# Shorter lags, the first output projection at the end of TensorE's slot, and plain fp32 in the first twelve slots

**Profiler page.** How to read it: one execution, slowest core, us unless ns; L and a number is a source line. 1 busy time by engine, 2 the same in 40 slices (tenths; PEclk the granted TensorE clock), 3 DMA queues, 4 the chain that set the end, 5 groups by cost and what they waited for, 6 DMA issues and landing times.

```text
span 1213.8 us, 15707 instructions
## 1 busy us (share of the span) xinstructions
PE 1185.5 (98%) x4609; PEld 808.5 (67%) x4609; DVE 1071.3 (88%) x1131; ACT 1081.3 (89%) x1325; POOL 665.5 (55%) x521
## 2 busy tenths in 40 slices
PE   8879899999999999999999999999999999999998
PEld 2667666666666666666666666666666666666665
DVE  2699999999999999999999999999999999999940
ACT  4478899999999999999999999999999999999963
POOL 0154555556556556655655565565566556556565
PEclk9879999999999999999999999999999999999999
DMA  8945343434433443343343343334433434433430
GB/s 299 347 131 149 94 97 98 98 98 98 97 101 94 105 97 97 97 98 101 95 103 97 97 97 97 100 96 104 97 97 97 97 97 98 104 97 98 98 82 16
DMA packets 68805, 132.42 MB, mean 109 GB/s; under 512 B 7785, under 2 KB 64937, under 8 KB 66857
## 3 DMA queue, kind: packets, MB, share of 16 engines
q0 software_dynamic: 29952, 51.13, 23.7%
q1 hardware_dynamic: 38824, 80.95, 17.8%
HBM read 23.42 MB, written 6.39 MB: 25 GB/s over the span
## 4 chain that ended last, share of the span: by engine, by line
PE 85%; DVE 3%; DMA 3%; issue 3%; POOL 3%; ACT 3%; SPq 0%; ACTq 0%; DVEq 0%; POOLq 0%
PE acc L552 26%; PE acc L494 12%; PE hid L524 7%; PE hid L525 7%; PE hid L526 7%; PE hid L479 7%; PE hid L478 7%; PE acc L499 3%; PE acc L497 3%; PE acc L496 3%; DMA g_lo<-work 2%; POOL g_neg L889 1%; PE acc L412 1%; PE hid L388 1%; DVE work L831 1%
## 5 line engine op out<-in xcount | busy, mean ns | idle before, releaser
L877 POOL TENSOR_TENSOR work<-work 128x960 f32<-128x960 f32 x208 | 372.1, 1789 | 185.2 <-DVE work L831 93.3
L552 PE MATMUL acc<-work,wout_sb 128*128 128x480 f32 x832 | 368.3, 565 | 0.0
L895 POOL DMA_DIRECT2D g_lo<-g_neg x208 | 183.9, 884 | 288.2 <-DMA g_lo<-work 274.8
L801 DVE TENSOR_TENSOR work<-work,hid 128x960 f32<-128x960 f32 x208 | 238.9, 1149 | 36.7 <-ACT work L635 33.7
L813 DVE SCALAR_TENSOR_TENSOR work<-work,coef_den 128x960 f32<-128x960 f32 x208 | 269.1, 1294 | 0.0
L831 DVE SCALAR_TENSOR_TENSOR work<-work,coef 128x960 f32<-128x960 f32 x208 | 252.3, 1213 | 16.9 <-ACT work L663 16.9
L806 DVE SCALAR_TENSOR_TENSOR work<-work,coef,hid 128x960 f32<-128x960 f32 x208 | 252.4, 1214 | 6.5
L660 ACT ACTIVATE work<-hid 128x960 f32<-128x960 f32 x208 | 205.3, 987 | 42.9 <-PE hid L526 42.9
L478 PE MATMUL hid<-q_att,aw_hi 113*128 113x480 f32 x416 | 224.5, 540 | 3.7 <-DVE work L806 3.7
L552 PEld LDWEIGHTS acc<-work,wout_sb 128*128 128x128 f32 x832 | 157.0, 189 | 102.4 <-issue 89.0
L635 ACT ACTIVATE work<-hid,coef 128x960 f32<-128x960 f32 x208 | 225.2, 1083 | 0.0
(11 more groups left out here) (104 smaller groups left out, 1180.0 us busy)
## 6 DMA issues: line engine op xcount, KB each, us to landing
g_lo<-work SPq DMA_DIRECT2D x208, 240.0 KB, 2.2
g_lo<-g_neg POOLq DMA_DIRECT2D x208, 240.0 KB, 3.2
outT<-y_out SPq DMA_DIRECT2D x26, 240.0 KB, 2.0
work<-v SPq DMA_DIRECT2D x6, 1024.0 KB, 7.1
work<-qT SPq DMA_DIRECT2D x12, 480.0 KB, 3.9
work<-kT SPq DMA_DIRECT2D x5, 1024.0 KB, 5.3
w_in_sb<-w_in SPq DMA_DIRECT2D x2, 1024.0 KB, 11.9
wout_sb<-w_out SPq DMA_DIRECT2D x2, 1024.0 KB, 8.9
```

Of the source, the lines that this page charges most:

```text
L552: mm = nc.tensor.matmul(acc2[:, 0:TILE], wout2_sb[:, 2 * po + c, :], rbuf[:, (j - LAG_OUT2) % R_BUFS, c, :], start=(po == 0 and c == 0), s ...
L801: nc.vector.tensor_tensor(u, u, h, ALU.mult).then_inc(v_ready, 1)
L877: nc.gpsimd.tensor_tensor(r, r, r, ALU.mult).then_inc(sq_ready, 1)
```

**Starting point.**

| what | before |
|---|---|
| time, median of 3 runs | 1213.0 us (1212.33 to 1213.03) |
| profiled execution: its own time, its span | 1215.61 us, 1213.8 us |
| busy over the span: PE, DVE, ACT, POOL | 98%, 88%, 89%, 55% |
| 250 to 1130 us (880 us): PE, DVE, ACT busy | 879.62, 827.87, 833.56 us; granted clock 1.00 |
| 110 to 130 us (20 us): PE, DVE, ACT busy | 17.12, 19.81, 17.25 us |
| PE's wait for `g_lo` up to 125.85 us, and the clock of 125 to 130 us | 1.31 us, 1.00 |
| PE's wait for `g_lo` up to 132.66 us, and the clock of 130 to 135 us | 2.90 us, 0.75 |
| chain that ended last, shares of the span | PE 85%; DVE, DMA, issue, POOL, ACT 3% each |

**Computes.**

```python
def sm(a, b):                              # softmax of scaled scores
    s = scale * (a @ b.transpose(0, 2, 1))
    e = np.exp(s - s.max(-1, keepdims=True))
    return e / (e.sum(-1, keepdims=True) + 1e-09)
x = sm(q, agents) @ (sm(agents, k) @ v)    # 49 agents

h = x @ w_in                               # first layer
P = a[0] + a[1]*h + a[2]*h*h + a[3]*h**3
Q = 1.0 + abs(b[0])*abs(h) + abs(b[1])*h*h
x = (P / (Q + 1e-06)) @ w_out

r = np.maximum(x @ w_in2, 0.0)             # second layer
out = (s * (r * r) + b2) @ w_out2
```

**Patch.** All lags but that of the negation become one slot shorter (4 to 3, 13 to 12, 15 to 14). The first output projection moves from behind the first hidden product to the end of TensorE's slot. The projections of the first twelve pairs, and those alone, are plain fp32 products, without `g_neg`, `g_lo` and their DMAs; GpSimd makes no `g_neg` any more. The two roundings of `w_out1` on ScalarE and the subtraction on GpSimd move from ahead of the slots into slots 3, 5 and 4. The copy of g waits for g, no longer for `g_neg`, and for the ring's buffer to be free. ScalarE's code for `x1` and its place in ScalarE's slot stay as they are.

```diff
-LAG_OUT1 = 4
+LAG_OUT1 = 3
 LAG_NEG = 2
-LAG_HID2 = 13
+LAG_HID2 = 12
 LAG_SQ = LAG_HID2 + 1
-LAG_OUT2 = 15
+LAG_OUT2 = 14
-NEG_ALONE = 12
+PLAIN = 12
+W1_SPLIT_SLOT = 3
...
+        def is_split(first, lag):
+            return lag + PLAIN <= first < SLOTS + lag
...
 # SyncE's slot
-                if runs(first, LAG_NEG):
+                if is_split(first, LAG_NEG):
                     gb = (j - LAG_NEG) % G_BUFS
-                    sp.wait_ge(*neg_made(tile, first, j, LAG_NEG))
+                    product = counted(at(1 - LAG_NEG))
+                    if first >= LAG_NEG + PLAIN + G_BUFS:
+                        freed = counted(at(1 - LAG_NEG - G_BUFS))
+                        sp.wait_ge(out1_done, freed)
+                        sp.sem_inc(lo_free, 1)
+                    sp.wait_ge(g_ready, product)
                     sp.dma_start(g_lo[:, gb, :].bitcast(F32), ubuf[:, (j - LAG_NEG) % U_BUFS, 1, :]).then_inc(g_copied[gb], 16)
...
 # TensorE's slot: behind the first hidden product
-                if runs(first, LAG_OUT1):
-                    ...
 # TensorE's slot: its end
                 if runs(first, LAG_HID2) and turns:
                     pe.wait_ge(q_att_ready, tile(0, 2))
                     hidden2(1)
+                if runs(first, LAG_OUT1):
+                    po = (j - LAG_OUT1) % PAIRS
+                    gb = (j - LAG_OUT1) % G_BUFS
+                    pe.wait_ge(g_ready, at(1 - LAG_OUT1))
...
+                    if po == 0 and first - LAG_OUT1 >= PAIRS:
+                        pe.wait_ge(x1_hi_ready, tile(LAG_OUT1, 0))
+                    x, u = acc1[:, 0:TILE], ubuf[:, (j - LAG_OUT1) % U_BUFS]
+                    nc.tensor.matmul(x, wout1_sb[:, 2 * po, :], u[:, 0, :], start=(po == 0), stop=False)
+                    if is_split(first, LAG_OUT1):
+                        pe.wait_ge(*neg_made(tile, j, LAG_OUT1))
+                        nc.tensor.matmul(x, wout1_neg_hi[:, po, :], g_neg[:, gb, :], start=False, stop=False)
+                        nc.tensor.matmul(x, wout1_neg_lo[:, po, :], g_neg[:, gb, :], start=False, stop=False)
+                        pe.wait_ge(glo_ready[gb], ring_count(tile, j, LAG_OUT1))
+                        nc.tensor.matmul(x, wout1_hi[:, po, :], g_lo[:, gb, :],
+                                         start=False, stop=(po == PAIRS - 1)).then_inc(out1_done, 1)
+                    else:
+                        nc.tensor.matmul(x, wout1_sb[:, 2 * po + 1, :], u[:, 1, :],
+                                         start=False, stop=(po == PAIRS - 1)).then_inc(out1_done, 1)
...
 # ScalarE, ahead of the slots
-            act.wait_ge(wout1_landed, 16)
-            nc.scalar.activation(wout1_hi[:], wout1_odd, ACT.Copy).then_inc(wout1_hi_ready, 1)
-            act.wait_ge(wout1_hi_ready, 1)
-            nc.scalar.activation(wout1_neg_hi[:], wout1_hi[:].bitcast(F32), ACT.Copy, scale=-1.0).then_inc(wout1_neg_hi_ready, 1)
```

More of the change, by code:

```diff
@@ L96 @@
 Q_STEPS = TILES // 2
-assert Q_STEPS <= LAG_HID2
+assert Q_STEPS <= LAG_HID2 + 1
 def build(nc, qT, kT, v, v_rest, agT, w_in1, w_out1, a, b, w_in2, w_out2, s2, b2, outT):
@@ L218, in build @@
         ln_ready, inv_ready, g_ready, out1_done = sem("ln_ready"), sem("inv_ready"), sem("g_ready"), sem("out1_done")
-        gneg_ready, lo_begun = [sem("gneg_by_vector"), sem("gneg_by_scalar"), sem("gneg_by_pool")], sem("lo_begun")
+        gneg_ready, lo_begun, lo_free, lo_next = [sem("gneg_by_vector"), sem("gneg_by_scalar")], sem("lo_begun"), sem("lo_free"), sem("lo_next")
         g_copied = [sem(f"g_copied{i}") for i in range(G_BUFS)]
@@ L260, in ring_count, with neg_made, steps_of @@
         def ring_count(tile, j, lag):
[L262 to L275, removed]
+            return tile(lag, 0) * (16 * PAIRS // G_BUFS) + (16 * ((j - lag) % PAIRS // G_BUFS + 1) - 16 * PLAIN // G_BUFS)
+        def neg_made(tile, j, lag):
+            done = tile(lag, 0) * (PAIRS // 2) + ((j - lag) % PAIRS // 2 + 1 - PLAIN // 2)
+            return gneg_ready[(j - lag) % 2], done
+        def is_split(first, lag):
+            return lag + PLAIN <= first < SLOTS + lag
+        def steps_of(first):
+            if first + 1 == min(LAG_HID2, Q_STEPS):
+                return range(first, Q_STEPS)
+            return range(first, first + 1) if first < min(LAG_HID2, Q_STEPS) else range(0)
         def runs(first, lag):
@@ L502, in slot @@
                         pe.wait_ge(aw_lo_ready, first + 1)
-                    if first < Q_STEPS:
-                        q_step(first)
+                    for n in steps_of(first):
+                        q_step(n)
                 if COLSUM_SLOT <= first < LAG_HID2:
@@ L557, in slot @@
                     hidden2(1)
+                if runs(first, LAG_OUT1):
+                    po = (j - LAG_OUT1) % PAIRS
+                    gb = (j - LAG_OUT1) % G_BUFS
+                    pe.wait_ge(g_ready, at(1 - LAG_OUT1))
+                    if first == LAG_OUT1:
+                        pe.wait_ge(wout1_landed, 16)
+                        pe.wait_ge(aw_lo_ready, 4)
+                    if first == LAG_OUT1 + PLAIN:
+                        pe.wait_ge(wout1_hi_ready, 1)
+                        pe.wait_ge(wout1_neg_hi_ready, 1)
+                        pe.wait_ge(wout1_neg_lo_ready, 1)
+                    if po == 0 and first - LAG_OUT1 >= PAIRS:
[12 more added lines that the diff above has]
+                                         start=False, stop=(po == PAIRS - 1)).then_inc(out1_done, 1)
             run_slots(pe, slot)
@@ L645, in slot @@
                     q_take(tile(0, 2), 1 - parity)
-                if runs(first, LAG_NEG) and neg_engine(first, j) == 1:
+                if is_split(first, LAG_NEG) and (j - LAG_NEG) % 2 == 1:
                     act.wait_ge(g_ready, at(1 - LAG_NEG))
-                    if first >= LAG_NEG + G_BUFS:
+                    if first >= LAG_NEG + PLAIN + G_BUFS:
                         act.wait_ge(out1_done, at(1 - LAG_NEG - G_BUFS))
@@ L665, in slot @@
                     q_exp(tile(0, 2), tile(0, 1))
-                if first < Q_STEPS:
-                    q_copy(first)
+                for n in steps_of(first):
+                    q_copy(n)
                 if first == 0:
@@ L670, in slot @@
                     nc.scalar.activation(win2_hi[:], w_in2_sb[:], ACT.Copy).then_inc(win2_hi_ready, 1)
+                if first == W1_SPLIT_SLOT:
+                    act.wait_ge(wout1_landed, 16)
+                    nc.scalar.activation(wout1_hi[:], wout1_odd, ACT.Copy).then_inc(wout1_hi_ready, 1)
+                if first == W1_SPLIT_SLOT + 2:
+                    act.wait_ge(wout1_hi_ready, 1)
+                    nc.scalar.activation(wout1_neg_hi[:], wout1_hi[:].bitcast(F32), ACT.Copy, scale=-1.0).then_inc(wout1_neg_hi_ready, 1)
                 if runs(first, LAG_OUT2) and last_of_tile(j, LAG_OUT2):
@@ L787, in slot @@
                 next_tile = first // PAIRS + 1 < TILES
-                if runs(first, LAG_NEG) and neg_engine(first, j) == 0:
+                if is_split(first, LAG_NEG) and (j - LAG_NEG) % 2 == 0:
                     gb = (j - LAG_NEG) % G_BUFS
                     dve.wait_ge(g_ready, at(1 - LAG_NEG))
-                    if first >= LAG_NEG + G_BUFS:
+                    if first >= LAG_NEG + PLAIN + G_BUFS:
                         dve.wait_ge(out1_done, at(1 - LAG_NEG - G_BUFS))
@@ L862, in _ @@
             q_rest(1)
-            pool.wait_ge(wout1_hi_ready, 1)
-            nc.gpsimd.tensor_tensor(wout1_neg_lo[:], wout1_hi[:].bitcast(F32), wout1_odd, ALU.subtract).then_inc(wout1_neg_lo_ready, 1)
             def slot(at, at2, tile, first, j):
@@ L872, in slot @@
                     if first <= SLOTS:
-                        if neg_engine(first, j) == 1:
+                        if is_split(first, LAG_NEG) and (j - LAG_NEG) % 2 == 0:
+                            pool.wait_ge(*neg_made(tile, j, LAG_NEG))
+                        else:
                             pool.wait_ge(g_ready, at(-1))
-                        else:
-                            pool.wait_ge(*neg_made(tile, first, j, LAG_NEG))
                     nc.gpsimd.tensor_tensor(r, r, r, ALU.mult).then_inc(sq_ready, 1)
@@ L883, in slot @@
                                             ALU.subtract).then_inc(win2_lo_ready, 1)
-                if runs(first, LAG_NEG) and neg_engine(first, j) == 2:
-                    gb = (j - LAG_NEG) % G_BUFS
[L886 to L892, removed]
+                if first == W1_SPLIT_SLOT + 1:
+                    pool.wait_ge(wout1_hi_ready, 1)
+                    pool.wait_ge(u_ready, at(1))
+                    nc.gpsimd.tensor_tensor(wout1_neg_lo[:], wout1_hi[:].bitcast(F32), wout1_odd, ALU.subtract).then_inc(wout1_neg_lo_ready, 1)
+                if is_split(first, LAG_NEG):
+                    gb = (j - LAG_NEG) % G_BUFS
+                    pool.wait_ge(*neg_made(tile, j, LAG_NEG))
+                    pool.sem_inc(lo_begun, 1)
```

(2 more changed lines are left out.)

**Forecast.** The prediction took TensorE, busy 879.62 of 880 us with a 5.27 us slot, to set the pace; 1213 - 6 (ends) + 46 (stalls for Relu) + 3 (waits for g_lo) = 1256 us, between 1234 and 1280.

**Effect.** Change in run time: +7.0%.

The kernel became slower: 1297.39 us (median of 4, 1296.73 to 1299.01) against 1212.66 us (1212.17 to 1213.03), a ratio of 1.0701 with a 95% interval of 1.0682 to 1.0719. That is 84.7 us more; the forecast was 1256 us, and its range ended at 1280 us.

The account below looks back on a forecast made before the run.

Parts of the forecast that it names:

- This mechanism: Once per tile, ScalarE's copy waits for the eighth projection, Relu ends late, TensorE stands 1.85 us; 46 us in 25 tiles.
- the first hidden product at 1.27 us: TensorE's slot: the only work, 1.27 us, to fill the 3.1 us from the projection to Relu's end.
- a side case: If TensorE's pauses of 1.85 us lower the clock, each tile pays about 1 us more, leading to some 1280 us.
- The ends: Opening and drain of the run: savings of about 6 us in all.
- the drain: End of the run: one slot fewer saves a second-layer share, 2.55 us.
- fewer early waits for `g_lo`: Opening of the run: fewer such waits may give some 3 us more.
- what holds the opening: Opening: VectorE, 19.81 of 20 us busy, holds it, so the plain products there hide.
- The allowance of 3 us for `g_lo`: First projection asks some 2.6 us sooner, its copy starts only 0.5 to 1 us earlier; 3 us for waits.

**Why the time came out slower, and why by more than forecast.**

**The main cause.** ScalarE runs its instructions in order, and its copies of `acc1`, once per tile, stand ahead of Ln and Relu. The change ends the projection that they wait for at the end of TensorE's slot. So ScalarE stood 2.5 us for TensorE, Relu came late, and TensorE, whose next product needs the PSUM banks that Relu empties, stood 2.15 to 2.25 us for ScalarE; behind 14 of these 24 stalls TensorE's clock also fell to its lower level for 3.4 us. With the two copies alone moved behind Exp, and nothing else changed, the time went from 1297.39 to 1220.33 us: 77 of the 85 us.

**This mechanism was forecast, its size was not.** The forecast named this chain and priced it at 1.85 us for each of 25 tiles, 46 us. The chain itself was right: 3.1 us from the projection to the end of Relu were forecast, and 3.1 us were measured (the product behind the projection starts at 614.47 us, Relu ends at 617.53). Wrong was what TensorE has to fill it with. The forecast took the first hidden product at 1.27 us, the distance from its start to the next product's start in the kernel before. There it stood behind a plain fp32 product, whose tail lies within that distance: its second matmul starts 0.60 us behind the first, which starts at 630.32 us,

```profile
630.92 0.38 PE L479 MATMUL hid<-q_att,aw_lo 113*128 113x480 f32 x1
```

against 0.21 us (614.47 to 614.68) behind the short product on `g_lo` in the changed kernel. There the whole product takes 0.87 us (614.47 to 615.34). The stall is 0.3 to 0.4 us longer for that: 53 us in 24 stalls from the second tile's copy to the last one's.

**The slot with the query turn was put at nothing, and this is the largest of the steps that failed.** Once per tile TensorE transposes the next tile's query weights in one of its slots, and ScalarE copies them out of PSUM as `q_att`. The forecast followed each lag's effect on the length of the run, and not which slot of the tile it moves a once-per-tile operation to. With the last lag at 14, a tile's first second-layer projection moves into this slot, and `y_out`, ScalarE's read-out of the tile before from the bank that this projection writes, to the slot before. TensorE then waits for `y_out` and again for `q_att`, and this slot takes 6.71 to 6.78 us. In the kernel before it takes 5.7 us (10.93 us together with the slot behind it, where an ordinary slot takes 5.26). That is 23 x 1.06 = 24 us, as priced in tiles without a fall of the clock. With the last lag alone put back to 15 the kernel took 1282.07 us; with the copies moved behind Exp, that same edit took the slot from 6.44 to 5.8 us and the time from 1220.33 to 1207.47 us. So the greater part of the growth is `y_out`, and the rest went with ScalarE's lateness after the copies.

**The clock was kept out of the sum.** The forecast gave a fall of the clock as a side case at about 1 us per tile, with which it came to 1280 us. A tile with a fall takes 46.8 us and one without 45.8 us, as priced. That the figure fits is luck: the slot of the stall is 1.65 us longer with a fall, and the slot with the query turn gives back some 0.7 us. There were 14 falls, 14 us, and they belonged in the sum. TensorE had done nothing for 2.15 to 2.25 us, and the fall came 0.2 to 1.6 us after it had started again; with the stall gone the clock stayed at 1.00. The Trainium skill, "TensorE: Matmul & The Clock Gate", section "What's actually happening", says that the clock has these two levels and follows how busy the engine has lately been; the trace agrees, with 0.72 on average in the six microseconds around a stall with a fall. What sets the 14 stalls apart from the 10 of the same length without a fall, no run here isolated.

**The ends gave more than forecast.** 6 us were forecast, 2.55 us for the drain and some 3 us for fewer early waits for `g_lo`. The traces have 11: the second tile's copy comes 9.6 us earlier, and the end is 1.3 us shorter. The forecast read VectorE, 19.81 of 20 us busy, as what holds the opening, so that plain products there would only hide behind it. The chain that ended last says otherwise. In the kernel before it runs from 70.45 to 132.66 us through GpSimd's `g_neg`, the DMA that copies g to `g_lo` and GpSimd's issue of the adding DMA, round after round, and not through VectorE. One round (start us, duration):

```profile
107.10 0.90 POOL g_lo L895
108.00 1.48 POOL g_neg L889
109.50 2.19 DMA g_lo<-work
111.73 0.52 issue
112.26 0.90 POOL g_lo L895
```

TensorE stood for the end of it in that opening, from 55 to 140 us (us in total, times, the longest):

```profile
PE acc L499 <- DMA g_lo<-g_neg: 9.9, 7, 3.4
```

So this term was 9.9 us and not some 3: in the changed kernel, whose first twelve projections are plain, no such wait is left. With the projection's place and all lags put back the kernel took 1201.22 us, 11.5 us less than before. So the gain needs none of the shorter lags; how it divides among the plain products, the moved roundings and the freer copy no run shows.

**The allowance of 3 us for `g_lo`** in the later tiles was not needed: no wait of TensorE for it remains from 250 to 1130 us.

The terms add up: 53 + 24 + 14 - 11 = 80 us, against 81.6 us between the two profiled spans; the profiled execution of the kernel before was itself 3 us slower than the median, which is the rest of the 84.7 us. Against the forecast's 1256 us the slot with the query turn adds 24 us, the clock 14 and the longer stall 7, and the ends and the allowance take off 5 and 3: 1293 us. With both waits taken away, the copies behind Exp and the last lag at 15, the kernel took 1207.47 us, faster than before.

**What to carry to other kernels.**

When a product moves within one engine's slot, look at every engine that reads it, and at what stands behind that read in the reader's own order: a copy that waits delays all that follows, and that comes back to the first engine. When a lag changes in a loop with once-per-tile operations, list which slot of the tile each of them lands in. The distance between two starts in a pipelined timeline holds the tail of the product before, so take a product's price from a place where the same kind stands ahead of it, and put a possible fall of the clock into the sum, once per stall. What holds a stretch is read from the chain that ended last: an engine that is busy all the time need not be on it.

**What the runs showed of the hardware that was not expected.**

VectorE's product L813 has two inputs in SBUF (the same tile twice) and takes 1.21 us as a rule. In the opening of the kernel before it took up to 3.03 us. The timeline of the kernel before, VectorE:

```profile
123.76 3.03 DVE L813 SCALAR_TENSOR_TENSOR work<-work,coef_den 128x960 f32<-128x960 f32 x1
```

GpSimd in that stretch:

```profile
123.23 0.84 POOL L853 TENSOR_TENSOR q_wgt<-q_wgt,q_rsum 120x196 f32<-120x196 f32 x1
123.70 1.52 POOL L905 TENSOR_TENSOR x_lo<-x,x_hi 128x480 fp32r<-128x480 f32 x1
124.88 1.73 POOL L889 TENSOR_SCALAR g_neg<-work 128x480 fp32r<-128x480 f32 x1
```

GpSimd ran from 123.23 to 126.61 us, and L813 ended at 126.79 us. Over the opening six such products lost 6.2 us (their durations less 1.22 us each); with GpSimd free of `g_neg`, in the changed kernel and in the one with lags and place put back, one product stands out by 0.3 us. So the busy time of an engine, here 19.81 of 20 us, can hold time that the same instruction does not need elsewhere: 1.8 us in the product at 123.76 us. The Trainium skill, "SBUF — State Buffer", section "SBUF: two separate sides", says that a VectorE instruction with two SBUF inputs and a GpSimd instruction that reads SBUF exclude each other. The trace agrees at 123.76 us; at 118.98 us, beside a single `g_neg` from 118.08 to 119.83 us, L813 took 1.21 us, which the sentence does not explain, and no run here isolated it.
